# One table set for Ln and Exp, squares on ScalarE, and a new order of scaling q and k in a gated scan

### What is the reference?

```python
mag = np.sqrt(a_re * a_re + a_im * a_im)
scale = np.minimum(mag, 0.999) / (mag + 1e-06)
a_re_n, a_im_n = a_re * scale, a_im * scale
for t in range(S):                       # B, H, S, D = 2, 8, 768, 48
    new_re = ar * S_re - ai * S_im       # ar, ai: the decays of step t
    new_im = ar * S_im + ai * S_re
    S_re, S_im = new_re + outer(k[t], v[t]), new_im
    y[t] = q[t] @ S_re
x = moe(y)      # 8 experts, top 1, capacity 384, F = 1024
out = glu(x)    # rms norm, silu(x Wg) * (x Wv), Wo; F2 = 1536
```

### What does the change do?

Ln and Exp of the decays' magnitudes and of the key inverses are taken from one function table set that is loaded by name, and Ln and Exp of one piece now follow each other. ScalarE squares the decays of pieces 1 and 3, before it was piece 1 alone. VectorE scales q's pieces 2 and 3 behind k's piece 0; the check of the ends stands ahead of k's last piece, whose final product is split in two halves with a semaphore of its own for the first. ScalarE takes the squares and inverses of pieces 2 and 3 in between copies of q and k, and VectorE copies the last two k groups in place of three. A semaphore that nobody waited for is gone.

```diff
             return (WG, WV)[n][:, half, :, bass.ds(i * PC, PC)]
 
         SC_BANK = (1, 2, 7)
-        LATE = NG // NPC // 2
+        LATE = 2
 
 
         PIECE_DONE = [2 * (JB - 1) + 2 * ((p + 1) * NB // NPC - 1) for p in range(NPC)]
...
 
             act.wait_ge(s["consts_ready"], 3)
             act.activation(early[:], tiny_bias[:, 0:1], ACT.Sqrt)
-            act.wait_ge(a_loaded[1], 32)
-            for half in range(2):
-                act.activation(steps(MAG[:, 1, half]), raw(half, 1), ACT.Square).then_inc(s["squares_ready"], 1)
-            for pieces in ((0,), (1, 2), (3,)):
-                for step in (magnitude, log, inverse):
-                    for p in pieces:
-                        step(p)
+            def squares(p):
+                act.wait_ge(a_loaded[p], 32)
+                for half in range(2):
+                    act.activation(steps(MAG[:, p, half]), raw(half, p), ACT.Square).then_inc(s["squares_ready"], 1)
+
+            def inverses(pieces):
+                act.preload_act_table_set("natural_log_exp_and_others")
+                for p in pieces:
+                    log(p)
+                    inverse(p)
+
+            squares(1)
+            magnitude(0)
+            inverses((0,))
+            act.preload_act_table_set("sqrt_and_others")
+            magnitude(1)
+            magnitude(2)
+            inverses((1, 2))
+            squares(3)
+            act.preload_act_table_set("sqrt_and_others")
+            magnitude(3)
+            inverses((3,))
 
 
             for g in range(NV // TG):
...
             inv_squares(0)
             inv_squares(1)
             q_piece(0)
-            for step in (inv_log, inv_estimate):
-                step(0)
-                step(1)
+            for p in range(2):
+                inv_log(p)
+                inv_estimate(p)
             q_piece(1)
-            for step in (inv_squares, inv_log, inv_estimate):
-                step(2)
-                step(3)
+            inv_squares(2)
             q_piece(2)
+            inv_log(2)
+            inv_estimate(2)
             q_piece(3)
-            for g in range(NG - LATE):
-                evac_turned(KTt, g, s["k_turned"], s["k_evac"], NG + g)
+
+            def k_piece(p):
+                for g in range(p * NG // NPC, min((p + 1) * NG // NPC, NG - LATE)):
+                    evac_turned(KTt, g, s["k_turned"], s["k_evac"], NG + g)
+
+            inv_squares(3)
+            k_piece(0)
+            inv_log(3)
+            inv_estimate(3)
+            for p in range(1, NPC):
+                k_piece(p)
 
 
             act.wait_ge(s["kh_stored"], 16 * (NPC - 1))
...
 
             def norm2(p):
                 dve.wait_ge(a_loaded[p], 32)
-                if p == 1:
-                    dve.wait_ge(s["squares_ready"], 2)
+                if p % 2 == 1:
+                    dve.wait_ge(s["squares_ready"], p + 1)
                 else:
                     for half in range(2):
                         link(dve.tensor_tensor(steps(MAG[:, p, half]), part(RAW[:, half], p),
...
             for p in range(NPC - 1):
                 norm2(p)
             scale_a(0)
+            scale_a(1)
             norm2(NPC - 1)
-            scale_a(1)
             scale_a(2)
             scale_a(3)
             dve.wait_ge(s["a_scaled"], NPC)
...
                 dve.tensor_tensor(part(QH, p), part(A, p), both(part(qq, p)), ALU.mult)\
                    .then_inc(s["q_scaled"], 1)
 
-            def scale_k(p):
-
+            def sharpen(p):
                 u, w = TMP[:, p % 2, 0], TMP[:, p % 2, 1]
                 dve.wait_ge(s["inv_ready"], p + 1)
                 refine(w, u, u, 0.0)
+
+            def scale_k(p, halves=1):
+                w = steps(TMP[:, p % 2, 1])
                 dve.wait_ge(k_loaded[p], 16)
-                link(dve.tensor_tensor(steps(w), steps(w), part(kk, p), ALU.mult))
+                link(dve.tensor_tensor(w, w, part(kk, p), ALU.mult))
                 dve.wait_ge(s["q_scaled"], p + 1)
-                dve.tensor_tensor(part(A, p), part(A, p), both(steps(w)), ALU.mult).then_inc(s["k_scaled"], 1)
+                n = PS // halves
+                for h in range(halves):
+                    rows = slice(p * PS + h * n, p * PS + (h + 1) * n)
+                    dve.tensor_tensor(A[:, rows], A[:, rows],
+                                      w[:, h * n:(h + 1) * n].unsqueeze(2).broadcast_to([P, n, 2, D]), ALU.mult)\
+                       .then_inc(s["k_scaled"] if h == halves - 1 else s["k_half"], 1)
 
             def finish_piece(p):
 
...
             inv_sum(1)
             scale_q(1)
             finish_piece(3)
+            sharpen(0)
             scale_k(0)
+            scale_q(2)
+            inv_sum(2)
+            scale_q(3)
 
             dve.tensor_copy(a_end[:], A[:, C - 1]).then_inc(s["ends_ready"], 1)
             ends = A[:, C - 1]
...
             link(dve.tensor_tensor(end_sq[:, 0], end_sq[:, 0], end_sq[:, 1], ALU.add))
             dve.tensor_reduce(end_min[:], end_sq[:, 0], AX, ALU.min).then_inc(s["min_ready"], 1)
 
+            sharpen(1)
             scale_k(1)
-            inv_sum(2)
+            sharpen(2)
             inv_sum(3)
-            scale_q(2)
-            scale_q(3)
             scale_k(2)
-            scale_k(3)
+            dve.wait_ge(s["min_turned"], 1)
+            link(dve.tensor_reduce(least[0:1, 0:1], bank[7][0:1, 0:P], AX, ALU.min))
+            link(dve.tensor_scalar(least[0:1, 1:2], least[0:1, 0:1], SAFE, None, ALU.is_ge))
+            dve.tensor_copy(safe[:], least[0:1, 1:2]).then_inc(s["safe_ready"], 1)
+            sharpen(3)
+            scale_k(3, halves=2)
 
             for g in range(NG - LATE, NG):
                 dve.wait_ge(s["k_turned"], g + 1)
                 dve.tensor_copy(KTt[:, :, g * TG:(g + 1) * TG],
                                 bank[(NG + g) % 6][0:R, :].rearrange("p (i n) -> p n i", i=TG))\
                    .then_inc(s["k_evac_late"], 1)
-            dve.wait_ge(s["min_turned"], 1)
-            link(dve.tensor_reduce(least[0:1, 0:1], bank[7][0:1, 0:P], AX, ALU.min))
-            link(dve.tensor_scalar(least[0:1, 1:2], least[0:1, 0:1], SAFE, None, ALU.is_ge))
-            dve.tensor_copy(safe[:], least[0:1, 1:2]).then_inc(s["safe_ready"], 1)
-
 
             def masks(c, groups=range(HG)):
                 for g in groups:
...
             pe.wait_ge(s["min_ready"], 1)
             pe.transpose(bank[7][0:1, 0:P], end_min[:], ident[:]).then_inc(s["min_turned"], 1)
             for g in range(NG):
-                if g % (NG // NPC) == 0:
+                if g == NG - NG // NPC:
+                    pe.wait_ge(s["k_half"], 1)
+                elif g == NG - NG // NPC // 2:
+                    pe.wait_ge(s["k_scaled"], NPC)
+                elif g % (NG // NPC) == 0:
                     pe.wait_ge(s["k_scaled"], g // (NG // NPC) + 1)
                 n = NG + g
                 turn(A, g, s["k_turned"], n, (s["q_evac"], n - 5) if n - 5 <= NG else (s["k_evac"], n - 5 - NG))
```

More of the change, by code:

```diff
@@ L269, in gated_scan_moe_glu_kernel @@
             inv_summed inv_ready
-            a_scaled prefix_prod prefix_done q_scaled k_scaled inv_squares q_turned q_evac k_turned k_evac k_evac_late
+            a_scaled prefix_prod prefix_done q_scaled k_half k_scaled inv_squares q_turned q_evac k_turned k_evac k_evac_late
             ends_ready ends_stored min_ready min_turned safe_ready
             kh_stored kh_stored_last ks_turned ks_evac sc_done sc_masked sums_done statex_ready state_prod states_ready st_turned st_evac
-            y_cleaned y_done y_evac y_turned x_evac tile_scored
+            y_done y_evac y_turned x_evac tile_scored
             general_in general_sqrt general_sq general_out general_stored general_prep
@@ L1348, in _ @@
             for b in range(B):
-                pe.matmul(bank[5 + b][:, 0:H // 2 * C], ident[:], zeros[:, 0:H // 2 * C], start=True, stop=True)\
-                  .then_inc(s["y_cleaned"], 1)
+                pe.matmul(bank[5 + b][:, 0:H // 2 * C], ident[:], zeros[:, 0:H // 2 * C], start=True, stop=True)
             for g in range(NG):
```

### What does the profiler show before the change?

The page is one execution under the profiler, slowest core; times in us unless marked ns, Lnnn a source line. Parts: engine busy times, 40 slices in busy tenths (PEclk is TensorE's granted clock), DMA queues, the critical chain, the costliest instruction groups (busy, mean ns, idle before and its releaser), DMA issues.

```text
span 626.3 us, 9882 instructions
## 1 busy us (share of the span) xinstructions
PE 506.6 (81%) x3859; PEld 496.1 (79%) x3859; DVE 390.8 (62%) x674; ACT 271.5 (43%) x524; POOL 62.5 (10%) x77
## 2 busy tenths in 40 slices
PE   0039703219999942999999999999999999999998
PEld 0029603219899941999999999999999999999997
DVE  4999999998767735788878886545124313512321
ACT  4942226369323323665666676554025203502220
POOL 1000000001000003203741001401100010010000
PEclk9999998659999975899999999999999999999999
DMA  8990000033976345477897774501000000000001
GB/s 321 338 198 1 1 0 1 1 153 133 252 165 135 87 140 192 129 249 239 210 297 232 231 259 150 182 22 39 26 13 1 14 25 2 1 13 26 2 1 38
DMA packets 63278, 70.75 MB, mean 113 GB/s; under 512 B 34960, under 2 KB 52752, under 8 KB 62720
## 3 DMA queue, kind: packets, MB, share of 16 engines
q1 hardware_dynamic: 57248, 59.67, 32.8%
q0 software_dynamic: 2880, 7.30, 3.6%
q10 hardware_dynamic: 3104, 3.16, 1.5%
HBM read 55.89 MB, written 14.22 MB: 112 GB/s over the span
## 4 chain that ended last, share of the span: by engine, by line
PE 73%; DVE 5%; DMA 1%; issue 1%; ACT 1%; DVEq 0%; POOL 0%; POOLq 0%; ACTq 0%
PE bank L1527 35%; PE bank L1613 12%; PE bank L1571 11%; PE bank L1386 4%; PE bank L1320 3%; PE bank L1456 2%; PE bank L1431 1%; PE bank L1459 1%; PE bank L1412 1%; DMA arena<-x_scratch,src_i 1%; PE bank L1536 1%; DVE arena L924 1%; PE bank L1440 1%; PE bank L1546 1%; PE bank L1487 0%
## 5 line engine op out<-in xcount | busy, mean ns | idle before, releaser
L1296 DVE TENSOR_TENSOR HF<-arena,bank 128x384 f32<-128x384 f32 x48 | 26.6, 553 | 91.2 <-PE bank L1527 86.7
L1527 PE MATMUL bank<-XNT,WG 128*128 128x384 f32 x432 | 82.9, 335 | 0.0
L1527 PE MATMUL bank<-XNT,WV 128*128 128x384 f32 x432 | 82.6, 334 | 0.0
L809 ACT ACTIVATE arena<-bank 128x384 f32<-128x384 f32 x48 | 23.6, 492 | 134.6 <-PE bank L1527 134.6
L1527 PEld LDWEIGHTS bank<-XNT,WV 128*128 128x128 f32 x432 | 75.6, 188 | 0.0
L1613 PE MATMUL bank<-WO,HT 128*128 128x384 f32 x432 | 75.5, 334 | 0.0
L1527 PEld LDWEIGHTS bank<-XNT,WG 128*128 128x128 f32 x432 | 75.5, 188 | 0.0
L1613 PEld LDWEIGHTS bank<-WO,HT 128*128 128x128 f32 x432 | 74.9, 188 | 0.0
L1527 PE MATMUL bank<-XDT,W 128*128 128x256 f32 x576 | 72.5, 288 | 1.6 <-DVE XDT L1170 1.3
L1527 PEld LDWEIGHTS bank<-XDT,W 128*128 128x128 f32 x576 | 71.9, 196 | 2.2 <-issue 2.2
L1320 PE MATMUL bank<-ident,arena 128*96 128x128 f32 x192 | 28.3, 321 | 53.3 <-DVE arena L913 53.3
(11 more groups left out here) (179 smaller groups left out, 798.3 us busy)
## 6 DMA issues: line engine op xcount, KB each, us to landing
S<-in_moe_w_dram SPq DMA_DIRECT2D x32, 768.0 KB, 7.0
kh_scratch<-arena SPq DMA_DIRECT2D x4, 1152.0 KB, 4.1
arena<-kh_scratch SPq DMA_DIRECT2D x6, 576.0 KB, 5.2
y_scratch<-arena ACTq DMA_DIRECT2D x16, 192.0 KB, 5.6
arena<-decay_scratch SPq DMA_DIRECT2D x14, 192.0 KB, 5.6
arena<-in_a_re_dram SPq DMA_DIRECT2D x4, 576.0 KB, 7.3
arena<-in_a_im_dram SPq DMA_DIRECT2D x4, 576.0 KB, 8.5
arena<-in_q_dram SPq DMA_DIRECT2D x4, 576.0 KB, 13.5
```

The source lines that it names most:

```text
L1296: dve.tensor_tensor(HF[:, f % 2, :], SG[:, f % 2, :], bank[4 + f % 2][:, 0:TB], ALU.mult)\
L1527: last = pe.matmul(to, l, r, start=(n == 0), stop=(n == len(steps) - 1))
```

### How long did it take before?

| | us |
|---|---|
| median of 3 runs (626.42 to 629.26) | 629.22 |
| the profiled execution's own time | 628.07 |
| its span | 626.3 |
| busy: PE / DVE / ACT / POOL | 506.6 / 390.8 / 271.5 / 62.5 |

### Faster or slower?

The kernel now needs 0.63% less time.

The changed kernel takes 624.29 us (median of 20 runs, 622.12 to 626.02), the kernel before 628.23 us (20 runs, 625.65 to 630.57). The ratio is 0.9937, 95% interval [0.9926, 0.9947], or 3.9 us less.

What follows compares the result with a forecast made beforehand. VectorE was taken to bound the kernel up to about 155 us; 2.74 + 0.5 + 1.07 - 0.7 = 3.6 us, plus 0.4 us for the copies, made 4.0 us: 625.2 us predicted, from 622.6 to 628.0.

Steps and rivals of the forecast that it cites:

- 2.74 us for the squares: In VectorE's queue at the front: the last decays' two squarings leave it, 2.74 us less.
- 0.5 us for the first inverse: In VectorE's front: most of the 0.61 us wait for the first inverse goes with one table load, 0.5 us less.
- the inverses come 2 to 3 us earlier: On ScalarE in the front: the inverses of pieces 1 and 2 come 2 to 3 us earlier.
- a wait of q's last sum: In VectorE's queue: the 1.07 us wait of q's last sum goes, as q's last pieces are scaled in between.
- the moved end check and the halves: Ahead of the last keys on VectorE: check about 0.6 us, halves about 0.1 us, together 0.7 us added.
- the last copies: On ScalarE after k's last scaling: the last copies should come 2.5 us after it, instead of 3.9 us.
- its way to a slower kernel: TensorE pauses before the last keys, its clock falls, the scan starts at half speed, losing 6 us: 631 us; slower 0.07.
- 0.4 us and no more: At the scan's start: the copies gain only 0.4 us, as the decays' fetch moves only with the last scaling.
- Behind the scan: The expert and GLU stages shift as they are.

### Why was the prediction right?

The forecast was 625.2 us; the kernel takes 624.29 us against 628.23. The forecast took 4.0 us off the 629.22 us known then for the kernel before, and 3.94 us were measured; the 0.9 us between 625.2 and 624.29 comes from that older time.

**The main cause: VectorE's queue sets the start of the scan, and its front, the work ahead of the prefix products, became 3.36 us shorter.** With the front part alone (one table set, the last squares on ScalarE, piece 1 scaled ahead of them) the kernel took 624.41 us, ratio 0.9942, against 624.29 us and 0.9937 for the whole change. VectorE works almost without a gap from the first decays at 6.4 us to the last scaled keys at 149.83 us (its longest wait is 1.66 us, for ScalarE's squares of piece 1), so what leaves it in the front leaves the end.

**Both halves of the front are needed.** With the last squares put back on VectorE the kernel took 627.14 us; with two table sets in place of one, and the logs again ahead of the inverses, it took 627.40 us; both ratios, 0.9989 and 0.9993, have intervals that hold 1. Without the squares VectorE's front is 2.7 us shorter (2.83 us between the two profiles, less 0.12 us by which the inputs came later in one), and the earlier first inverse gives the rest of the 3.36 directly, about 0.65 us. But taking the squares away also takes away what VectorE did while it waited for the inverse of piece 1: with two sets it waited 2.98 us there, which is the whole gain of the squares. With one set, and the Exp of piece 1 ahead of the Ln of piece 2, the inverse is ready 0.03 us before VectorE asks for it. The forecast had both terms (2.74 us for the squares, 0.5 us for the first inverse), and noted that the inverses come 2 to 3 us earlier, but not that the gain hangs on that. The Trainium skill ("ScalarE: Activation LUTs", section "Table sets: the hidden batching unit") says that one set holds both Ln and Exp, so that one load serves both; the trace agrees, with one load of 1.28 us at 13.18 us, Ln at 14.47 and Exp at 15.76 right behind it.

**The order of q and k: a small term, about rightly sized.** The forecast took 1.07 us off for a wait of q's last sum and put 0.7 us on for the moved end check and the halves, 0.37 us in all. Between the front part alone and the whole change the last scaling differs by 0.54 us (150.37 against 149.83 us): the wait is gone, the moved check takes 0.55 us and the halves cost 0.07 us, which makes 0.45 of the 0.54. The times, 624.41 and 624.29 us, are too close to tell it.

**The sum.** 2.74 + 0.5 + 1.07 - 0.7 = 3.6 us were forecast for the last scaling, 3.88 us were measured: the front measured 3.36 us against 2.74 + 0.5 = 3.24, and the rest 0.52 against 0.37.

**Where a step failed: the last copies.** The forecast had k's last copies end 2.5 us after the last scaling, in place of 3.9. They ended 3.85 us after the last scaling, as long as before (3.9 us), though ScalarE's backlog was gone and the piece came in halves. TensorE had paused 2.81 us in front of the last piece, its granted clock went from 1.00 to 0.50, that is from 2.4 to 1.2 GHz, and the piece took 4.18 us to turn. In the profile with 20 more transposes in that pause the clock stayed at 1.00, the piece took 2.82 us, and the last copy came 2.48 us after the last scaling. With two table sets the clock stayed up without them, and the copies came 2.49 us after it. So the lower clock is shown to be what made the copies late; that the transposes were what held it is not shown, with one profile of each. The forecast named this fall of the clock only as its way to a slower kernel, by 6 us in the scan; the scan itself ran at the full clock.

**Why that cost nothing.** The forecast gave the copies 0.4 us and no more, since the decays of the ends are fetched only behind the store of the last keys. That bound was real: with TensorE kept busy the copies came 1.4 us earlier, VectorE waited 1.42 us for the decays in place of 0.17, and the kernel took 624.45 us. So even the 0.4 us were not had: the first state product moved by 3.82 us, no more than the last scaling. The 0.4 us too much and the 0.27 us too little in the sum nearly cancel: that the total came out so close, 4.0 forecast and 3.94 measured, is in part luck.

**Behind the scan.** It was forecast to shift as it is. The scan does: its steps start 3.8 us earlier, and the gather of the first expert's rows starts 4.3 us earlier (236.62 us against 240.90). The wait for these rows varies from one execution to the next, 8.16 us before, 9.37 us after, and 6.74 to 7.62 us in three of the experiments (the fourth does not show it whole), though no run changes it. So the one pair of profiles is 3.1 us apart behind it and 2.5 us at the end, where the medians differ by 3.9.

### What carries over to other kernels?

Before moving work from a full engine to one with room, look at what that work was covering: here the squares also hid the wait for an inverse, and moving them paid nothing until the inverse came earlier too. Where two chains leave the same point and end within 0.2 us of each other, as the copies and the fetch of the decays do here, shortening one alone gains no more than that; shorten what stands ahead of both. Clearing a consumer's backlog can leave it pauses, as TensorE had here before the last piece, and its granted clock may be lower behind them; so read the clock in the stretch where the pieces arrive, not its mean.

### What did the runs show that was not expected?

The same pause did not always lower TensorE's clock. Ahead of k's last piece TensorE paused 2.81 us in the profile of the changed kernel, 2.81 us in the run with the last squares back on VectorE and 2.82 us in the run with two table sets; the granted clock fell to 0.50 in the first two and stayed at 1.00 in the third. The last piece then took 4.18, 5.35 and 2.83 us to turn. TensorE's timeline and a stretch within the last piece (the last number but two is the granted clock), with the squares back and then with two table sets:

```profile
151.44 5.35 PE L1353 MATMUL bank<-ident,arena 128*96 128x128 f32 x24 [2.81 <-DVE arena L952]
...
153.00:154.00 1.00, 1.00 (x6) 0.94 (x5) 0.00 (x0) 0.74 (x2) 0.93 (x4) 0.50 0.70 295
```

```profile
153.03 2.83 PE L1357 MATMUL bank<-ident,arena 128*96 128x128 f32 x24 [2.82 <-DVE arena L956]
...
154.00:155.00 1.00, 1.00 (x12) 1.00 (x10) 0.24 (x1) 1.00 (x3) 0.70 (x3) 1.00 0.00 0
```

So the pause alone does not decide it, and what does stays open.

In the run with the squares back, the slowest of the three, the copies did set the start: the first state product came 11.72 us after the last scaling, where the other five profiles show 10.73 to 10.92 us. So about 0.9 us of the spread between executions can come from this clock. The Trainium skill ("TensorE: Matmul & The Clock Gate", section "Part 1: The HAM clock gate") says that the clock's rise varies from run to run of the same kernel; the three profiles show such variation for its fall, in one execution of each of three kernels.
